# Leaky ReLU of the first FFN on 1004 elements at a time, with the scaled ReLU kept in PSUM

## The diff under test

The tile `neg` in SBUF is dropped. ScalarE writes the scaled ReLU of both halves in one operation into the PSUM pair that held the products a and b of the same f. The multiply-add on VectorE, the high half on ScalarE and the low half on GpSimd then each work on both halves, 2 x 502 elements, in one operation, and the semaphores count one per f in place of two. TensorE writes a PSUM pair again after the multiply-add has read it, where it waited for h before.

```diff
--- before.py
+++ after.py
@@ -105,7 +105,6 @@
         fft.close()
 
         h = sb("h", [P, 2, 2, CW], F32)
-        neg = sb("neg", [P, 2, CW], F32)
         a_sb = sb("a_sb", [P, CW], F32)
         g_hi = sb("g_hi", [P, 2, 2, CW], F32R)
         g_lo = sb("g_lo", [P, 2, 2, CW], F32R)
@@ -424,7 +423,10 @@
                 was = slot_before(kind, c, f, prev)
                 if was:
 
-                    pe.wait_ge(h_done if was[0] == 1 else silu_done, halves(was[1], was[2], 1))
+                    if was[0] == 1:
+                        pe.wait_ge(g_done, slots(was[1], was[2]))
+                    else:
+                        pe.wait_ge(silu_done, halves(was[1], was[2], 1))
                 fs = slice(f * P, (f + 1) * P)
                 if kind == 1:
                     if f == 0:
@@ -459,7 +461,10 @@
                         pe.wait_ge(x3_dve, 2 * before[1] + (s + 1))
                     if f == 0 and before and before[0] == 2:
                         pe.wait_ge(out_act, 2 * before[1] + (s + 1))
-                    pe.wait_ge(lo1_done if kind == 1 else lo2_done, halves(c, f, s))
+                    if kind == 1:
+                        pe.wait_ge(lo1_done, slots(c, f))
+                    else:
+                        pe.wait_ge(lo2_done, halves(c, f, s))
                     hi, lo = (wo1_hi, wo1_lo) if kind == 1 else (wo2_hi, wo2_lo)
                     for t in range(KT):
                         w = slice(f * D + t * P, f * D + (t + 1) * P)
@@ -601,22 +606,21 @@
                     if kind == 1:
                         if f == LAG - 1 and prev:
                             evacuate(*prev)
-                        for s in range(2):
-                            act.wait_ge(h_done, halves(c, f, s))
-                            if not (isinstance(c, int) and c == 0 and f == 0):
-                                act.wait_ge(g_done, halves(c, f - 1, s))
-                            nc.scalar.activation(neg[:, s, :], h[:, i, s, :], ACT.Relu, scale=slope[:, f:f + 1]
-                                                 ).then_inc(neg_done, 1)
+                        act.wait_ge(h_done, halves(c, f, 1))
+                        nc.scalar.activation(PS[:, 4 + 2 * i:6 + 2 * i, 0:CW], h[:, i, :, :], ACT.Relu,
+                                             scale=slope[:, f:f + 1]).then_inc(neg_done, 1)
                         wait_g_free(act, kind, c, f, prev)
-                        for s in range(2):
-                            act.wait_ge(g_done, halves(c, f, s))
-                            nc.scalar.activation(g_hi[:, i, s, :], h[:, i, s, :], ACT.Copy).then_inc(hi1_done, 1)
+                        act.wait_ge(g_done, slots(c, f))
+                        nc.scalar.activation(g_hi[:, i, :, :], h[:, i, :, :], ACT.Copy).then_inc(hi1_done, 1)
                     else:
                         was = slot_before(kind, c, f, prev)
                         for s in range(2):
                             act.wait_ge(h2_done, halves(c, f, s))
 
-                            act.wait_ge(lo1_done if was[0] == 1 else lo2_done, halves(was[1], was[2], s))
+                            if was[0] == 1:
+                                act.wait_ge(lo1_done, slots(was[1], was[2]))
+                            else:
+                                act.wait_ge(lo2_done, halves(was[1], was[2], s))
                             nc.scalar.activation(h[:, i, s, :], PS[:, 4 + 2 * i + s, 0:CW], ACT.Silu
                                                  ).then_inc(silu_done, 1)
                         if f == LAG - 1 and prev:
@@ -786,17 +790,19 @@
                         for s, op in enumerate((ALU.subtract, ALU.add)):
                             if was:
 
-                                dve.wait_ge(lo1_done if was[0] == 1 else lo2_done, halves(was[1], was[2], s))
+                                if was[0] == 1:
+                                    dve.wait_ge(lo1_done, slots(was[1], was[2]))
+                                else:
+                                    dve.wait_ge(lo2_done, halves(was[1], was[2], s))
                             nc.vector.tensor_tensor(h[:, i, s, :], a_sb[:, :], PS[:, set_ + 1, 0:CW], op
                                                     ).then_inc(h_done, 1)
                         if early:
                             early(f)
                         if f == LAG - 1 and prev:
                             evacuate(*prev)
-                        for s in range(2):
-                            dve.wait_ge(neg_done, halves(c, f, s))
-                            nc.vector.scalar_tensor_tensor(h[:, i, s, :], neg[:, s, :], sign[:, f:f + 1],
-                                                           h[:, i, s, :], ALU.mult, ALU.add).then_inc(g_done, 1)
+                        dve.wait_ge(neg_done, slots(c, f))
+                        nc.vector.scalar_tensor_tensor(h[:, i, :, :], PS[:, set_:set_ + 2, 0:CW], sign[:, f:f + 1],
+                                                       h[:, i, :, :], ALU.mult, ALU.add).then_inc(g_done, 1)
                     else:
                         wait_g_free(dve, kind, c, f, prev)
                         if f == LAG - 1 and prev:
@@ -869,10 +875,9 @@
 
                 for f in range(FT):
                     i = f % 2
-                    for s in range(2):
-                        pool.wait_ge(hi1_done, halves(c, f, s))
-                        nc.gpsimd.tensor_tensor(g_lo[:, i, s, :], h[:, i, s, :], g_hi[:, i, s, :].bitcast(F32),
-                                                ALU.subtract).then_inc(lo1_done, 1)
+                    pool.wait_ge(hi1_done, slots(c, f))
+                    nc.gpsimd.tensor_tensor(g_lo[:, i, :, :], h[:, i, :, :], g_hi[:, i, :, :].bitcast(F32),
+                                            ALU.subtract).then_inc(lo1_done, 1)
                     if piece is not None and piece + f < N_WO1 + N_W2:
                         split_piece_lo(pool, piece + f)
                     if not is_chunk(c, 0) and f in (6, 8, 10, 12):
```

## The program it belongs to

```python
X = np.fft.fft(np.fft.fft(x, axis=1), axis=2).real.reshape(6016, 256)
h = X @ w_in
g = np.maximum(h, 0.0) + alpha * np.minimum(h, 0.0)
y = g @ w_out
h2 = y @ w2_in
return (h2 * (1.0 / (1.0 + np.exp(-h2)))) @ w2_out
```

## Where the time went without the edit

| what | us |
|---|---|
| time, median of 3 runs | 1007.07 (1006.95 to 1007.23) |
| span of the profiled execution | 1007.1 |
| TensorE busy | 976.6 (97%) |
| VectorE busy | 643.2 (64%) |
| ScalarE busy | 437.2 (43%) |
| GpSimd busy | 366.4 (36%) |
| VectorE busy from 484 to 492 us, in a phase of kind 1 | 7.53 of 8.00 |
| VectorE busy from 532 to 540 us, in a phase of kind 2 | 2.65 of 8.00 |
| first matmul of a first product to that of the next f, 501.07 to 505.17 us | 4.10 |
| the scaled ReLU's pair on ScalarE, from 500.97 us | 1.32 |
| GpSimd's pair of low halves, from 499.72 us | 2.51 |
| granted TensorE clock, 484 to 540 us | 1.00 |

### One profiled run, no edit

One profiled execution on the slowest core, in us unless ns is written; L12 is line 12 of the kernel. 1 busy time (PEld: TensorE's weight loads), 2 busy tenths in 40 slices (PEclk: granted clock), 3 DMA queues, 4 the chain that ended last, 5 costly groups with the idle time before them and its releaser, 6 DMA issues.

```text
span 1007.1 us, 12318 instructions
## 1 busy us (share of the span) xinstructions
PE 976.6 (97%) x4172; PEld 783.6 (78%) x4172; DVE 643.2 (64%) x957; ACT 437.2 (43%) x713; POOL 366.4 (36%) x300
## 2 busy tenths in 40 slices
PE   7699899999999999999999999999999999999998
PEld 3357667788888888888888888888888888888886
DVE  4789999974348974438975338975347984443433
ACT  3346666662216662216662125662225652222211
POOL 4659999850005850004860004760004770000000
PEclk9899999999999999999999999999999999999999
DMA  9653121000001000001000001000001000001001
GB/s 270 165 185 115 53 63 42 1 11 1 1 1 63 0 11 0 0 0 61 0 10 0 0 0 61 0 10 0 0 0 41 0 0 1 1 1 41 1 1 41
DMA packets 17848, 31.47 MB, mean 31 GB/s; under 512 B 3760, under 2 KB 13865, under 8 KB 17062
## 3 DMA queue, kind: packets, MB, share of 16 engines
q1 hardware_dynamic: 17816, 31.07, 10.2%
HBM read 21.79 MB, written 9.26 MB: 31 GB/s over the span
## 4 chain that ended last, share of the span: by engine, by line
PE 81%; POOL 1%; DVE 0%; ACT 0%; issue 0%; ACTq 0%
PE PS L415 27%; PE PS L416 27%; PE PS L417 27%; POOL g_lo L874 0%; DVE h L798 0%; POOL x_lo L235 0%; ACT neg L608 0%; DVE stage L768 0%; ACT g_hi L613 0%; ACT wo_hi L221 0%; ACT x_hi L581 0%; ACTq L612 0%; DVE a_sb L782 0%
## 5 line engine op out<-in xcount | busy, mean ns | idle before, releaser
L874 POOL TENSOR_TENSOR g_lo<-h,g_hi 128x502 fp32r<-128x502 f32 x192 | 257.5, 1362 | 430.0 <-ACT g_hi L613 430.0
L415 PE MATMUL PS<-g_lo,wo_hi 128*128 128x502 f32 x768 | 301.4, 393 | 11.1 <-POOL g_lo L874 7.6
L416 PE MATMUL PS<-g_hi,wo_lo 128*128 128x502 f32 x768 | 299.4, 390 | 0.0
L417 PE MATMUL PS<-g_hi,wo_hi 128*128 128x502 f32 x768 | 298.6, 389 | 0.0
L620 ACT ACTIVATE h<-PS 128x502 f32<-128x502 f32 x192 | 113.0, 591 | 354.7 <-PE PS L417 354.6
L806 DVE CAST g_hi<-h 128x502 fp32r<-128x502 f32 x192 | 80.5, 419 | 281.2 <-PE PS L417 278.6
L798 DVE SCALAR_TENSOR_TENSOR h<-neg,sign,h 128x502 f32<-128x502 f32 x192 | 191.3, 1036 | 26.6 <-ACT neg L608 26.6
L415 PEld LDWEIGHTS PS<-g_lo,wo_hi 128*128 128x128 f32 x768 | 144.4, 188 | 50.8 <-POOL g_lo L874 11.9
L417 PEld LDWEIGHTS PS<-g_hi,wo_hi 128*128 128x128 f32 x768 | 144.6, 188 | 30.0
L416 PEld LDWEIGHTS PS<-g_hi,wo_lo 128*128 128x128 f32 x768 | 144.6, 188 | 29.0
L608 ACT ACTIVATE neg<-h,slope 128x502 f32<-128x502 f32 x192 | 126.8, 708 | 68.6 <-DVE h L790 68.6
(11 more groups left out here) (84 smaller groups left out, 740.5 us busy)
## 6 DMA issues: line engine op xcount, KB each, us to landing
out_dram<-stage SPq DMA_DIRECT2D x12, 502.0 KB, 3.3
xin<-xfold_dram SPq DMA_DIRECT2D x4, 1032.0 KB, 14.8
stage<-w_out_dram SPq DMA_DIRECT2D x16, 256.0 KB, 3.1
uv_scratch<-uv_out SPq DMA_DIRECT2D x4, 753.0 KB, 6.1
uv<-uv_scratch SPq DMA_DIRECT2D x6, 502.0 KB, 4.0
w_raw<-w_in_dram SPq DMA_DIRECT2D x8, 256.0 KB, 7.3
stage<-w_in_dram SPq DMA_DIRECT2D x8, 256.0 KB, 2.9
xin<-xfold_dram SPq DMA_DIRECT2D x2, 975.6 KB
```

Of the source, the lines that this page charges most:

```text
L415: nc.tensor.matmul(dst, a_hi, b_lo, start=first, stop=False)
L416: nc.tensor.matmul(dst, a_lo, b_hi, start=False, stop=False)
L417: last = nc.tensor.matmul(dst, a_hi, b_hi, start=False, stop=final)
L874: nc.gpsimd.tensor_tensor(g_lo[:, i, s, :], h[:, i, s, :], g_hi[:, i, s, :].bitcast(F32), ALU.subtract).then_inc(lo1_done, 1)
```

## Forecast, written ahead of the run

TensorE was taken to bound the kernel before, VectorE's longer loop to pace the first FFN after. 1007 us plus 31 (21 over four phases, about 10 in the first two) minus 7 of old stalls gave 1031 us, range 1012 to 1048.

## On the chip

The edit cost 2.3% of the run time.

The changed kernel took 1029.12 us (median of four executions, 1029.00 to 1032.43) against 1007.01 us before (1006.70 to 1007.23). The ratio is 1.0228, with a 95% interval of 1.0216 to 1.0240: 22.1 us slower. The profiled execution took 1029.00 us, with a span of 1027.2 us. The mean granted TensorE clock was 0.994 of its full 2.4 GHz in the profiled execution before and 0.996 after, so the clock has no part in the loss.

The account below looks back on a forecast made before the run.

Parts of the forecast that it names:

- The mechanism that it named: First FFN: merging removes half-by-half overlap, so VectorE's loop per f becomes 4.42 us, 0.32 above TensorE's.
- the terms for the first two phases: First two phases, back to back: the change adds about 10 us, and most of the old 7.6 us of stall lies there.
- the start of each later phase: Path to a finished low half about 7.4 us, against 8.2 us covered; evacuation at the second f adds about 1.5 us stall.
- The forecast loop: VectorE per f of the first FFN: a_sb, both h, ReLU wait and multiply-add sum to 4.42 us.
- old stalls: TensorE's waits on the first FFN's low half before the change, 7.6 us in all; 7 us taken off the sum.
- escape the slowing: VectorE's merged multiply-add, reading PSUM, takes about 1.25 us beside a busy GpSimd and isn't slowed to 2.73 us.
- The strongest way to a faster kernel: First FFN: the lag of two f hides the longer path, unslowed GpSimd removes old stalls: 1000 us; chance of faster 0.10.

## Looking back

### Why the prediction was right

The forecast was 1031 us, slower, within 1012 to 1048; the chip took 1029.12 us. The mechanism that it named, a loop on VectorE longer than TensorE's time, was there at the forecast size. That the total came within 2 us is partly luck: the terms for the first two phases were both far off and cancelled, and those for the start of each later phase were mis-sized.

**Main cause: the merged ReLU lengthens a loop on VectorE beyond TensorE's time.** VectorE makes `a_sb` (product a with a correction added) and both h of an f, waits for ScalarE's scaled ReLU, does the multiply-add, and only then goes on to the next f. With halves, the ReLU of the first half ran while VectorE made the second h, and VectorE waited 0.20 us. With one operation of 1004 elements the ReLU starts when both h are done, and VectorE waits 1.17 us at every f. The loop is then 4.38 us, where TensorE's eighteen matmuls need 4.09 us. TensorE pauses for the difference at twelve f of each later phase, by the starts of its matmuls: 12 x 0.28 = 3.4 us of the 5.4 us that it loses there, four times over. The other 2.0 us go ahead of the second products of the first two f, as told below.

In the changed kernel with the ReLU alone put back to two operations the loop was 3.98 us, the twelve pauses were gone, and the time was 1007.03 us, 22.1 us less, though ScalarE was busier by 17.1 us with the ReLU. (About 14 us of that came back in the four later phases and 8 us in the first two, so that the total of before was met by coincidence.) With the high and low halves alone put back to two operations the loop stayed at 4.38 us, the twelve pauses stayed, and the time was 1023.70 us.

**The forecast loop** of 4.42 us was summed from the durations of the kernel before: 1.13 us for a ReLU of 1004 elements and 1.25 us for the multiply-add. Measured: 1.10 us, 1.26 us and a loop of 4.38 us. The excess over TensorE was 0.29 us an f instead of 0.32.

**The start of a later phase.** The forecast held that from the end of the first product to a finished low half the path would grow to about 7.4 us, within the 8.2 us that TensorE covers with other products, and that only the second f, where ScalarE first copies out the results of the phase before, would stall TensorE, by about 1.5 us. TensorE's timeline after, around the first low halves of the first and the second f, then GpSimd's and ScalarE's:

```profile
464.50 0.38 PE L416 MATMUL PS<-uv_hi,G_hi 128*128 128x502 f32 x1
465.68 0.46 PE L414 MATMUL PS<-g_lo,wo_hi 128*128 128x502 f32 x1 [0.79 <-POOL g_lo L879]
...
469.64 0.38 PE L416 MATMUL PS<-uv_hi,G_hi 128*128 128x502 f32 x1
470.75 0.50 PE L414 MATMUL PS<-g_lo,wo_hi 128*128 128x502 f32 x1 [0.73 <-POOL g_lo L879]
```

```profile
463.19 2.35 POOL L879 TENSOR_TENSOR g_lo<-h,g_hi 128x1004 fp32r<-128x1004 f32 x1 [89.31 <-ACT g_hi L614]
468.34 2.35 POOL L879 TENSOR_TENSOR g_lo<-h,g_hi 128x1004 fp32r<-128x1004 f32 x1 [2.81 <-ACT g_hi L614]
```

```profile
463.01 1.89 ACT L600 ACTIVATE stage<-PS 128x1004 f32<-128x1004 f32 x2
464.79 1.10 ACT L610 ACTIVATE PS<-h,slope 128x1004 f32<-128x1004 f32 x1
```

The pause at 465.68 us is for the low half of the first f, which no evacuation delays: it is ready at 463.19 + 2.35 = 465.54 us, 8.8 us after its first product ended at 456.70. The 7.4 us were too short: `a_sb` starts only at 457.57 us, when VectorE is done with the phase before, and from there the path takes 8.0 us. The pause at 470.75 us is for the low half of the second f, whose ReLU can start only at 464.79 us, behind the evacuation, which makes VectorE's interval there 5.15 us instead of 4.38. From start to start TensorE loses about 1.0 us each time: 2.0 us in place of 1.5. With 12 x 0.28 = 3.4 us behind them, where 12 x 0.32 = 3.8 were forecast, this makes the 5.4 us that were also forecast. The four later chunks together lose 22.0 us, where 21 were forecast.

**The first two phases: forecast wrongly, but it cancelled.** They were to cost 10 us more and give back 7 us of old stalls; they cost 0.1 us in all. The step that failed is the pace taken for them before. The forecast reckoned with TensorE's pace there, and took the 7.6 us of idle time that the table of waits gives for the low half as all that was lost. By the starts of its matmuls TensorE lost about 18 us there, before the change as after it. From the first phase to the middle of the second GpSimd splits a piece of weights at every f, and at nearly all of these f it and the multiply-add, with its two SBUF inputs, slowed each other. The kernel before, VectorE's timeline around the start of the second phase, and GpSimd's:

```profile
142.38 2.44 DVE L798 SCALAR_TENSOR_TENSOR h<-neg,sign,h 128x502 f32<-128x502 f32 x2 [0.20 <-ACT neg L608]
144.74 0.73 DVE L782 SCALAR_TENSOR_TENSOR a_sb<-u_mid,g_mid,PS 128x502 f32<-128x502 f32 x1
145.56 1.27 DVE L790 TENSOR_TENSOR h<-a_sb,PS 128x502 f32<-128x502 f32 x2
147.03 2.44 DVE L798 SCALAR_TENSOR_TENSOR h<-neg,sign,h 128x502 f32<-128x502 f32 x2 [0.20 <-ACT neg L608]
```

```profile
142.49 1.78 POOL L227 TENSOR_TENSOR wo_lo<-stage,wo_hi 128x512 fp32r<-128x512 f32 x1
144.25 2.94 POOL L874 TENSOR_TENSOR g_lo<-h,g_hi 128x502 fp32r<-128x502 f32 x2
147.14 1.79 POOL L227 TENSOR_TENSOR wo_lo<-stage,wo_hi 128x512 fp32r<-128x512 f32 x1
```

The pair of multiply-adds took 2.44 us and VectorE's loop 147.03 - 142.38 = 4.65 us; GpSimd, slowed as well, went round in the same time without a pause. So before the change these f were already paced by VectorE and GpSimd together, and not by TensorE. After the change, in the first phase:

```profile
102.12 1.26 DVE L804 SCALAR_TENSOR_TENSOR h<-PS,sign,h 128x1004 f32<-128x1004 f32 x1 [1.17 <-ACT PS L610]
...
106.55 1.26 DVE L804 SCALAR_TENSOR_TENSOR h<-PS,sign,h 128x1004 f32<-128x1004 f32 x1 [1.17 <-ACT PS L610]
```

Here the loop is 4.43 us. The merged ReLU added its wait, the operand in PSUM took the slowing away, and from the first `a_sb` of the first phase to that of the third phase of the first FFN the two came out even (234.21 us before, 234.32 us after). That the multiply-add would escape the slowing was forecast rightly: over the whole run it lies between 1250 and 1266 ns, where the halves before went from 727 to 1847 ns.

**The two parts apart.** The kernel before with only the ReLU moved to PSUM, in halves, took 991.68 us, 15.3 us less than before. The change with only the ReLU in SBUF took 1048.11 us, 41.2 us more. The change holds a gain and a larger loss. On top of the PSUM operand the merging costs 1029.12 - 991.68 = 37.4 us, of which putting the ReLU alone back gains 22.1. The other 15.3 us lie in the first two phases (about 8 us) and at the first two f of the later ones (1.9 us a chunk); how they divide between the merged multiply-add and the merged high and low halves was not isolated. Early in a later phase, where VectorE does not wait for TensorE, its loop is 3.50 us with the ReLU in PSUM by halves, 3.98 us with all but the ReLU merged, and 4.38 us with the ReLU merged too: only the last step crosses TensorE's 4.09 us.

**The strongest way to a faster kernel**, as the forecast named it, was a lag of two f that hides the longer path, with GpSimd freed from the slowing, at 1000 us. The lag hid a loop of 3.57 and 4.88 us by turns, as VectorE had it toward the end of each later phase before, where TensorE lost nothing; it did not hide one of 4.38 us at every f. The other half of it came true: with the ReLU moved to PSUM alone the old pauses went, and the kernel took 991.68 us.

### What to carry to other kernels

Before merging two small operations, write down the loop of the engine that runs in order through them: what it does per step, and what it waits for on other engines in between. Merging saves busy time on each engine, and takes away the overlap between producer and consumer; if the loop is close to the bottleneck's time per step, a wait of one microsecond per step costs more than the saved overhead. Of a change with several parts, try each by itself: here one part by itself gained 15 us, and putting another back gained 22. And measure a bottleneck's pauses from start to start: here the table of TensorE's waits for the low half grew by 5.5 us where the kernel lost 22.

### What the runs showed of the hardware that was not expected

The slowing between VectorE and GpSimd was known from the profile before, but not its form. In the kernel before, VectorE's timeline and then GpSimd's around 502 us:

```profile
501.72 1.05 DVE L798 SCALAR_TENSOR_TENSOR h<-neg,sign,h 128x502 f32<-128x502 f32 x1 [0.20 <-ACT neg L608]
502.69 1.77 DVE L798 SCALAR_TENSOR_TENSOR h<-neg,sign,h 128x502 f32<-128x502 f32 x1
```

```profile
500.95 1.28 POOL L874 TENSOR_TENSOR g_lo<-h,g_hi 128x502 fp32r<-128x502 f32 x1
502.18 1.74 POOL L235 TENSOR_TENSOR x_lo<-x,x_hi 128x502 fp32r<-128x502 f32 x1
```

Unslowed, the multiply-add takes 0.73 us (its shortest in the kernel before) and GpSimd's `x_lo` 1.29 us (with the ReLU in PSUM). Here the times fit taking turns: `x_lo`, recorded from 502.18 us, ended at 503.92, which is 1.29 us counted from 502.63, shortly before the first multiply-add's end at 502.77; the second multiply-add, recorded from 502.69, ended at 504.46, which is 0.73 us counted from 503.73, shortly before the end of `x_lo`. Read so, each waits for nearly all of the other rather than running at half speed, and starts 0.14 to 0.19 us before the other's recorded end. The Trainium skill, page "SBUF — State Buffer", section "Who interferes with whom", says that a VectorE instruction with two SBUF inputs contends with a GpSimd instruction that reads SBUF, and that one with at most one SBUF input outside the two-port modes does not. The runs agree: with the ReLU's result in PSUM, and GpSimd doing the same operations beside it, the multiply-add on 502 elements took 726 to 743 ns. The same page, section "SBUF: two separate sides", calls the shared pair an exclusive lock that the first to start holds for the whole instruction; the times above agree with that but for the 0.14 to 0.19 us.

The size of what this cost was not expected either. When the ReLU alone moved to PSUM, VectorE's busy time fell from 643.2 to 592.3 us and GpSimd's from 366.4 to 334.1 us: GpSimd's split of a piece of the first FFN's second weights fell from 1619 to 1305 ns and `x_lo` from 1727 to 1295 ns. The time from the first `a_sb` of the first phase to that of the third phase of the first FFN shrank by 16.0 us, although no engine was given less to compute.
